# Chunk 0's results taken to rows of x on the chip, x of tile 1 in two loads, blank products in the opening

### What does this kernel compute?

```python
def _attn_ref(q, k, v, beta):           # 4 x 8 heads, 768 tokens, head_dim 48
    k_n = k / (np.linalg.norm(k, axis=-1, keepdims=True) + 1e-06)
    for t in range(S):
        y[:, :, t] = np.einsum('bhd,bhde->bhe', q[:, :, t], state)
        v_old = np.einsum('bhde,bhd->bhe', state, kt)
        state = state + bt[:, :, :, None] * np.einsum('bhd,bhe->bhde', kt, vt - v_old)
...
x = attn_out.transpose(0, 2, 1, 3).reshape(3072, 384)
h = np.maximum(x @ w_in, 0.0)           # w_in 384 x 2048
x = (h * h) @ w_out                     # w_out 2048 x 384
h = np.maximum(np.maximum(x @ w1, x @ w2), x @ w3)   # 384 x 768 each
out = h @ w_out2                        # 768 x 384
```

### What does the change do?

The values of chunk 0 are also copied from PSUM into a zeroed buffer (`padded`, in x_out's place), so that each product of `first_result` writes an exact piece of rows of x into one of three banks; ScalarE and VectorE then take x_hi and x_lo from these banks directly. S of chunk 0 moves behind the start of the feed. The weights' low parts are made a quarter of all three blocks at a time, and H waits for its quarter only. X of tile 1 is loaded in two halves. The chain of tile 1 starts at step 28 of the feed in place of 19. Blank products are issued in the opening: 16 in place of 10 ahead of X, 2 within T, and 4, 4 and 3 behind T, V and Y.

```diff
+        PIECES = [(0, 0, 0, 96), (1, 0, 96, 32), (1, 1, 0, 64), (2, 1, 64, 64), (2, 2, 0, 32), (3, 2, 32, 32), (3, 2, 64, 64)]
+        assert sum(p[3] for p in PIECES) == KM * P and NP // NB * 2 * D == KM * P
+        pad_at = [sum(p[3] for p in PIECES[:e]) for e in range(len(PIECES) + 1)]
+        zeroed = x_out[:, 0:NG * NB * pad_at[-1]]
+        padded = [zeroed[:, NG * NB * at:NG * NB * (at + p[3])].rearrange("p (g b m) -> p g b m", g=NG, b=NB)
+                  for at, p in zip(pad_at, PIECES)]
...
-            return [("X", 0), ("lo", 0), ("lo", 1), ("lo", 2), ("T", 0), ("V", 0), ("root", 1), ("Y", 0), ("S", 0)]
+            return [("X", 0), ("lo", 0), ("lo", 1), ("lo", 2), ("lo", 3), ("T", 0), ("V", 0), ("root", 1), ("Y", 0)]
         def chain_end():
-            return [("Q", 1), ("R", 1), ("V", 1), ("Y", 1), ("S", 1)]
+            return [("S", 0), ("Q", 1), ("R", 1), ("V", 1), ("Y", 1), ("S", 1)]
...
-        EARLY, SWITCH = 0, 19
+        EARLY, SWITCH = 0, 28
...
-                steps = merged(first, chain_end(), 2, 17) + merged(rest, chain(1), 0, len(rest) - 9) + [("x", 1)]
+                steps = merged(first, chain_end(), 2, 19) + merged(rest, chain(1), 0, len(rest) - 8) + [("x", 1)]
...
-                steps = merged(steps, chain(t + 1), 4 if t == 1 else 2, 27) + [("x", t + 1)]
+                steps = merged(steps, chain(t + 1), 5 if t == 1 else 2, 27) + [("x", t + 1)]
...
-        for point in ("X", "T", "V", "Y"):
+        for point in ("X", "T", "V"):
             BANKS[point, 0] = (0, 1)
-        BANKS["Q", 0] = BANKS["S", 0] = (2, 3)
+        BANKS["Q", 0], BANKS["Y", 0] = (2, 3), (2, 0, 1)
...
-                if w == ("x", 0):
-                    pe, opening = max(pe, 70.5), False
+                tile += what == "result"
+                if w in (("V", 0), ("Y", 0), ("x", 0)):
+                    pe = {"V": 55.0, "Y": 59.0, "x": 60.5}[what]
+                    opening = what != "x"
...
+        def padded_values(x):
+            rows = slice(CK * x, CK * x + CK)
+            for e, (n, k, row, count) in enumerate(PIECES):
+                at = 2 * D * n + D * x - P * k - row
+                first, end = max(0, -at), min(D, count - at)
+                if first < end:
+                    src = four[rows, 0:NG, 0:NP * D].rearrange("p g (n b d) -> p n g b d", n=NP // NB, b=NB)
+                    yield padded[e][rows, :, :, at + first:at + end], src[:, n, :, :, first:end]
+        N_PAD = [sum(1 for _ in padded_values(x)) for x in range(2)]
...
+            def x_load(t, to):
+                sp.wait_ge(st_y, N_ST * (2 * t - (to.stop < TT_)))
+                sp.wait_ge(h_p, NF if to.stop < TT_ else step0(t))
+                cols = slice(t * TT_ + to.start, t * TT_ + to.stop)
                 for k in range(KM):
-                    sp.dma_start(x_hi[:, k, :].bitcast(F32), xh_v[:, k, cols]).then_inc(ld_x[k], 16)
-                    sp.dma_start(x_lo[:, k, :].bitcast(F32), xl_v[:, k, cols]).then_inc(ld_x[k], 16)
+                    sp.dma_start(x_hi[:, k, to].bitcast(F32), xh_v[:, k, cols]).then_inc(ld_x[k], 16)
+                    sp.dma_start(x_lo[:, k, to].bitcast(F32), xl_v[:, k, cols]).then_inc(ld_x[k], 16)
...
+                    if i == 3:
+                        x_load(1, slice(0, HALF_T))
...
-                    x_load(i)
+                    x_load(i, slice(HALF_T if i == 1 else 0, TT_))
...
+            nc.gpsimd.memset(zeroed, 0.0).then_inc(pad_set, 1)
...
-            def weights(n):
-                src, raw, hi, lo = pieces[n]
-                pool.wait_ge(w_hi_set, n + 1)
-                for part in range(W_PARTS):
+            def weights(part):
+                for n in range(KM):
+                    src, raw, hi, lo = pieces[n]
+                    pool.wait_ge(w_hi_set, n + 1)
...
+                    ae.wait_ge(pad_set, 1)
+                    ae.wait_ge(v_p, 4)
+                    for dst, src in padded_values(0):
+                        copy(dst, src).then_inc(vp_set[0], 1)
+                    ae.wait_ge(vp_set[1], N_PAD[1])
...
+            def x_first_high():
+                for k in range(KM):
+                    ae.wait_ge(y_p, k + 1)
+                    copy(x_hi[:, k, 0:HALF_T], BANKS["Y", 0][k][:, 0:HALF_T]).then_inc(xh0_set, 1)
...
+            def values_padded():
+                ve.wait_ge(pad_set, 1)
+                ve.wait_ge(v_p, 4)
+                for dst, src in padded_values(1):
+                    nc.vector.tensor_copy(dst, src).then_inc(vp_set[1], 1)
+            def x_first_low():
+                for k in range(KM):
+                    ve.wait_ge(xh0_set, k + 1)
+                    nc.vector.tensor_tensor(x_lo[:, k, 0:HALF_T], BANKS["Y", 0][k][:, 0:HALF_T],
+                                            x_hi[:, k, 0:HALF_T].bitcast(F32), ALU.subtract).then_inc(xl0_set, 1)
...
+                    if r == 0 and j:
+                        free_bank((("Q", 0), 1))
+                        keep_busy(2, hid[0])
...
+            def first_result():
+                pe.wait_ge(m_set, 2)
+                for done, count in zip(vp_set, N_PAD):
+                    pe.wait_ge(done, count)
+                for k in range(KM):
+                    free_bank(BEFORE["Y", 0][k])
+                    for g in range(NG):
+                        for b in range(NB):
+                            col = CK * (NB * g + b)
+                            for e, (n, part, row, count) in enumerate(PIECES):
+                                if part == k:
+                                    last = mm(BANKS["Y", 0][k][row:row + count, col:col + CK], padded[e][:, g, b, :],
+                                              mt[:, g, NB * n + b, :])
+                    last.then_inc(y_p, 1 if k + 1 < KM else 2)
...
+                if i < NF and f % (NF // W_PARTS) == 0:
+                    pe.wait_ge(w_lo_set, KM * (f // (NF // W_PARTS) + 1))
+                if i == NF:
+                    pe.wait_ge(ld_x0, 64)
...
+                    if i == 0:
+                        pe.wait_ge(xl0_set, k + 1)
...
+                        pe.wait_ge(ld_x[k], 32 * t + 32)
...
+            OPENING_PAUSES = {"T": 4, "V": 4, "Y": 3}
...
-                    pe.wait_ge(inv_step, N_INV - 2)
-                    keep_busy(10)
+                    pe.wait_ge(inv_step, N_INV - 3)
+                    keep_busy(16)
...
+                if what in OPENING_PAUSES and i == 0:
+                    keep_busy(OPENING_PAUSES[what], hid[0])
```

More of the change, by code:

```diff
@@ L152, in build @@
         y_p, yh_set, yl_set, st_y = sem("y_p"), sem("yh_set"), sem("yl_set"), sem("st_y")
+        pad_set, vp_set, xh0_set, xl0_set = sem("pad_set"), [sem("v_padded_0"), sem("v_padded_1")], sem("xh0_set"), sem("xl0_set")
         st_y0_hi = [sem("st_first_y_hi_g0"), sem("st_first_y_hi_g1")]
         st_y0_lo = [sem("st_first_y_lo_g0"), sem("st_first_y_lo_g1")]
-        ld_x0, ld_x = [sem("ld_x0_first"), sem("ld_x0_second")], [sem(f"ld_x_{k}") for k in range(KM)]
+        ld_x0, ld_x = sem("ld_x0_second"), [sem(f"ld_x_{k}") for k in range(KM)]
         h_p, relu_set, g_set, gh_set, gl_set = sem("h_p"), sem("relu_set"), sem("g_set"), sem("gh_set"), sem("gl_set")
@@ L310, in vector_order @@
             on_ve = {"norm": 2.2, "X": 1.2, "T": 1.2, "Q": 1.4, "R": 1.1, "S": 1.1, "Y": 1.4, "weights2": 2.3, "split": 1.8}
-            out, todo, pe, ve, opening = [], [], 4.0, 4.0, True
+            out, todo, pe, ve, opening, tile = [], [], 4.0, 4.0, True, 0
             free = {}
@@ L315, in fill @@
                 nonlocal ve
-                while todo and free.get(todo[0][:3], 0) <= ve and ve + todo[0][3] <= until:
-                    ve += todo[0][3]
+                while todo and max(ve, free.get(todo[0][:3], 0)) + todo[0][3] <= until:
+                    ve = max(ve, free.get(todo[0][:3], 0)) + todo[0][3]
                     out.append(todo.pop(0)[:3])
@@ L348, in vector_order @@
                     free["gather", i // 2, 0] = pe + 1.6
-                if what in on_ve:
+                if what in on_ve or w == ("V", 0):
                     if what in us:
-                        fill(pe - (0.0 if opening else 1.0))
-                    ve = max(ve, pe) + on_ve[what]
-                    if w not in (("R", 0), ("Q", 0), ("T", 0)):
+                        fill(pe - (0.0 if opening else 0.2 if tile == 0 else 1.0))
+                    ve = max(ve, pe) + on_ve.get(what, 1.2)
+                    if w not in (("R", 0), ("Q", 0), ("T", 0)) and (what != "V" or i == 0):
                         out.append((what, i, 0))
@@ L370, in emptied @@
                     "R": [(r_set, 2 * n + half - 1)], "V": [(v_set, 2 * n + half + 1)],
-                    "S": [(s_set, 2 * n + half + 1)], "Y": [(yl_set, 2 * n + half + 1)]}[what]
+                    "S": [(s_set, 2 * n + half + 1)], "Y": [(yl_set, 2 * n + half - 1)] if n else [(xl0_set, half + 1)]}[what]
+        def padded_values(x):
[7 more added lines that the diff above has]
```

(83 more changed lines are left out.)

### What does the profiler show before the change?

The page is one execution under the profiler, slowest core; times in us unless marked ns, Lnnn a source line. Parts: engine busy times, 40 slices in busy tenths (PEclk is TensorE's granted clock), DMA queues, the critical chain, the costliest instruction groups (busy, mean ns, idle before and its releaser), DMA issues.

```text
span 898.0 us, 23071 instructions
## 1 busy us (share of the span) xinstructions
PE 850.4 (95%) x10240; PEld 726.4 (81%) x10240; DVE 425.3 (47%) x602; ACT 328.4 (37%) x572; POOL 186.3 (21%) x159
## 2 busy tenths in 40 slices
PE   4349899999999999999999999999999999999998
PEld 4339899888888888878888887888888888888887
DVE  6987757844675587358741102223232322323332
ACT  3334454454335434543444446542121212212111
POOL 1166533132213231323132223410000000000000
PEclk7568999999999999999999999999999999999999
DMA  9532425502451245124503055020020202010011
GB/s 298 183 90 64 125 82 153 177 2 86 129 162 52 82 128 167 36 82 134 172 24 95 11 186 196 0 96 11 1 71 0 71 1 72 1 36 0 7 30 36
DMA packets 51667, 75.16 MB, mean 84 GB/s; under 512 B 5616, under 2 KB 33136, under 8 KB 51184
## 3 DMA queue, kind: packets, MB, share of 16 engines
q1 hardware_dynamic: 49856, 72.80, 27.1%
q10 hardware_dynamic: 1712, 0.89, 0.4%
HBM read 54.79 MB, written 18.87 MB: 82 GB/s over the span
## 4 chain that ended last, share of the span: by engine, by line
PE 88%; DVE 6%; DMA 3%; POOL 1%; issue 1%; ACT 1%; SPq 0%; ACTq 0%; POOLq 0%; DVEq 0%
PE att L1055 48%; PE acc L1055 40%; DMA x_lo<-x_lo_scratch 1%; POOL act_lo L559 1%; DMA w_raw<-in_w 1%; DVE tt L927 1%; DVE tb L910 1%; DVE rw L906 1%; DMA qb<-in_k_t 0%; DVE tx L918 0%; DVE gb L831 0%; DMA ka<-in_k_t 0%; DVE gb L796 0%; DMA x_lo_scratch<-y_lo 0%; DVE rw L895 0%
## 5 line engine op out<-in xcount | busy, mean ns | idle before, releaser
L559 POOL TENSOR_TENSOR act_lo<-act,act_hi 128x512 fp32r<-128x512 f32 (+1 forms) x112 | 134.7, 1204 | 370.5 <-ACT act_hi L579 356.9
L579 ACT ACTIVATE act_hi<-act 128x512 fp32r<-128x512 f32 (+1 forms) x142 | 82.8, 583 | 209.7 <-DVE act L1041 118.4
L1041 DVE TENSOR_TENSOR act<-att,act 128x512 f32<-128x512 f32 x72 | 49.8, 692 | 177.9 <-PE att L1055 177.9
L1055 PE MATMUL acc<-act_hi,w_out_hi 128*128 128x512 f32 (+1 forms) x336 | 126.0, 375 | 1.0 <-POOL act_lo L559 0.5
L1055 PE MATMUL acc<-act_lo,w_out_hi 128*128 128x512 f32 (+1 forms) x336 | 121.3, 361 | 0.0
L1055 PE MATMUL acc<-act_hi,w_out_lo 128*128 128x512 f32 (+1 forms) x336 | 121.3, 361 | 0.0
L1055 PEld LDWEIGHTS acc<-act_hi,w_out_hi 128*128 128x128 f32 x336 | 63.8, 190 | 14.1 <-POOL act_lo L559 3.5
L1055 PE MATMUL att<-x_hi,w_in_hi 128*128 128x512 f32 (+1 forms) x168 | 63.3, 377 | 9.6 <-DMA x_lo<-x_lo_scratch 9.6
L1055 PEld LDWEIGHTS acc<-act_hi,w_out_lo 128*128 128x128 f32 x336 | 63.9, 190 | 9.7
L1055 PEld LDWEIGHTS acc<-act_lo,w_out_hi 128*128 128x128 f32 x336 | 63.9, 190 | 8.4
L668 ACT ACTIVATE act<-act 128x512 f32<-128x512 f32 (+1 forms) x112 | 63.9, 571 | 3.6
(11 more groups left out here) (124 smaller groups left out, 1511.6 us busy)
## 6 DMA issues: line engine op xcount, KB each, us to landing
kb<-in_k_t SPq DMA_DIRECT2D x26, 192.0 KB, 3.4
qb<-in_q_t SPq DMA_DIRECT2D x24, 192.0 KB, 3.5
bv<-in_v_tok SPq DMA_DIRECT2D x12, 384.0 KB, 3.0
kn<-in_k_tok SPq DMA_DIRECT2D x12, 384.0 KB, 3.9
x_hi_scratch<-y_hi SPq DMA_DIRECT2D x48, 96.0 KB, 2.2
x_scratch<-x_out SPq DMA_DIRECT2D x6, 768.0 KB, 3.7
out<-x_out SPq DMA_DIRECT2D x47, 96.0 KB, 2.2
x_lo_scratch<-y_lo SPq DMA_DIRECT2D x44, 96.0 KB, 2.2
```

The costliest lines, as they stand in the source:

```text
L559: nc.gpsimd.tensor_tensor(slot(act_lo, i), slot(act, i), slot(act_hi, i).bitcast(F32), ALU.subtract).then_inc(gl_set, 1)
L579: return nc.scalar.activation(dst, src, ACT.Copy, scale=scale)
L1041: nc.vector.tensor_tensor(a, hid2[(3 * i + j) % 4][:, :], a, ALU.max).then_inc(max_set, 1)
L1055: return nc.tensor.matmul(dst, lhsT, rhs, start=start, stop=stop)
```

### How long did it take before?

| | |
|---|---|
| median of 3 runs | 899.33 us (898.94 to 899.6) |
| profiled execution | 899.78 us, span 898.0 us |
| TensorE busy | 850.4 us, 95% |
| VectorE, ScalarE, GpSimd busy | 425.3, 328.4, 186.3 us |
| mean granted clock of TensorE | 0.968 of full |
| chain that ended last | PE 88%, DVE 6%, DMA 3% |

### What was expected?

TensorE, busy 95% of the span, was taken to bound the kernel from the first hidden product on. The terms 5.5 - 1.2 + 1 + 2 + 1 - 1 gave 7.3 us gained, so 892.0 us, range 888.5 to 895.5.

### Did it help?

The edit saved 1.1% of the run time.

The changed kernel takes 888.42 us (median of 7 runs, 887.52 to 894.28) against 899.09 us before in the same rounds. The ratio is 0.9894 (95% interval 0.9874 to 0.9914), about 9.5 us faster. The profiled execution took 887.52 us.

The account below looks back on a forecast made before the run.

Parts of the forecast that it names:

- Start of the feed near 61.5: Opening: with the scratch trip removed, the feed starts near 61.5 us, not 67.02; 5.5 us gained.
- The copies of the values, six on ScalarE: Opening, after chunk 0's values end at 54.2: eleven small copies, six on ScalarE, need about 2.1 us, until 56.4.
- The 28 results products: Opening: 28 products of 128 rows replace 64 small ones of 1.96 us; estimated 0.16 us each, 4.5 us, until 60.9.
- S of chunk 0 in the stream: S of chunk 0, 2.3 us in the opening, moves into the stream: about 1.2 us lost at full clock.
- Clock at the start of the feed: Feed's start, at clock 0.50 before: denser products and blanks give back 1 of roughly 2.5 us.
- X of tile 1: Chain 1's first product waited 2.35 us for VectorE; coming nine feed steps later, 2 us of it is gone.
- x of tile 1: Tile 1's first product waited 1.9 us for x; with half the bytes late, 1 us is gained.
- Packed chain 1: Chain 1 packed into 28 steps where it had 36; its dependent pieces may wait: 1 us lost.
- the other side: VectorE is behind with tile 1's inverse; packed chain waits at X, T and each state: near 902 us; slower 0.05.
- its two terms: In the case near 902 us, packed chain waiting on VectorE: 5.5 us given back and 3 us more.

### Why was the prediction right in its direction and size, and where its steps missed?

The forecast was 892.0 us, range 888.5 to 895.5, faster with a chance of 0.90. The measured ratio of 0.9894 on 899.33 us is 889.8 us. The median of the changed kernel's seven runs is 888.42, a tenth under the low end; two later sets of the same instructions gave 892.19 and 892.45, and all fifteen executions have a median of 891.6. By the three ratios (0.9894, 0.9916, 0.9903) the gain is 7.6 to 9.5 us, where 7.3 was forecast.

**The cause.** The kernel became faster because TensorE lost its idle waits and the half clock behind them: the wait of 7.7 us for chunk 0's x to come back from DRAM, the 2.35 us of X of tile 1 for VectorE, and the 1.9 us for x of tile 1. This took two things together. Results kept on the chip start the feed earlier, at 60.8 to 66.2 us in the profiles of the changed kernel against 67.0 before. The new plan of the chains, with VectorE's order fitted to it, lets that head start through. With the plan and x in halves alone, and the results still over the scratch, the kernel took 896.31 us, 3.8 us faster than before by its ratio of 0.9958; so these give four tenths to half of the gain, and the results' way with the blanks, S moved and the weights by quarters gives the rest, whose shares no run separates. With the results on the chip but chain 1 started at step 19 again it took 899.95 us, no gain at all, and with the planner's room ahead of a chain piece back at 1.0 us from 0.2 it took 906.07 us, 13 to 15 us more than the changed kernel by their ratios. The planner's room for VectorE is the largest single lever that was tried here.

- **Start of the feed near 61.5, 5.5 us gained.** It is what the first profile shows, by parts that missed both ways. The copies of the values, six on ScalarE, were put at 2.1 us and took 1.1 (five on VectorE took 1.3), so the results products began at 55.9 and not 56.4. The 28 results products were put at 4.5 us and took 5.0; the row of before that was read as 64 products is 32, with two records each. But the step took one opening for all executions. In another execution of the same kernel these products ran at half clock for 7.55 us, and the feed started at 66.2, a gain of 0.9 us. The changed kernel's times go from 887.5 to 894.3 us, and this is a part of that spread: the two profiled executions with short openings took 887.5, the one with the long opening 893.1.
- **The trip that was left out.** The Trainium skill, "DMA: Bandwidth & Descriptors", on where the 2 us of a transfer go, puts most of this fixed part in the confirmation that the last byte has landed. No run here splits a transfer into its parts. In the kernel before, the stores of chunk 0's results landed 2.3 and 3.1 us after their issue (medians of the high and the low parts) and the loads 3.4 and 2.9 us after theirs. A load stood behind its store, so the low part's 3.1 and 2.9 us are most of the wait of 7.7 us.
- **S of chunk 0 in the stream, 1.2 us lost.** It took 1.6.
- **Clock at the start of the feed, 1 us gained of 2.5.** Mis-sized, and both ways: the granted clock over the first 5 us went from 0.50 to 1.00, all of 2.5 us, in the short opening; in the long one it is still 0.50 for 3.4 us. Without the 13 blanks the feed started at half clock and the kernel took 893.39 us.
- **X of tile 1, 2 of its 2.35 us gained.** The wait went entirely. The step left out the 1.7 us at half clock behind it (granted 0.57 over 106 to 110 us).
- **x of tile 1, 1 of 1.9 us gained.** The wait went entirely, and 1.5 us at half clock behind it too. With one load in the changed kernel the wait was 1.15 us, in place of none, and no half clock followed. In the kernel before it was 1.9 us, with only the start of chain 1 moved there 1.6 us, and with 24 blanks ahead of its feed 1.0 us. So its size varies with one load too, and how much of it the earlier chain took is not shown.
- **Packed chain 1, 1 us lost.** Wrong: nothing was lost, since no piece of chain 1 waited. But the reason why is a part of the change that the forecast never spoke of and that the diff above leaves out, the 0.2 us of room for VectorE in tile 0 in place of 1.0. Moving the start of chain 1 alone, in the kernel before, took 905.13 us: X of tile 2 waited 3.7 us. So the mechanism that was named for the other side, VectorE behind with the inverse, was real, and larger than it was priced: near 902 us, where its two terms on top of 892.0 give 900.5, and 906.07 us was measured with the old room. It was named at tile 1's inverse; it strikes at tile 2's as well. It did not come true in the changed kernel because VectorE's order had been changed with the plan.

That the total came out so close is in part luck. In the short opening the sum left out 3.2 us of half clock behind two waits, 1.5 us at the feed's start and 1.2 us of the waits themselves, and took off 1 us for the packed chain that did not come; against these stood 0.4 us more for S and a new wait of 0.6 us for w_out's low part. The span fell by 12.3 us, 5 us more than forecast. In the long opening 4.6 us of the head start were missing, and the span fell by 6.6 us. The forecast knew of neither form, and the measured gain, made up of both, lies between them.

### What carries over to other kernels?

A wait on a saturated engine cost twice here: the wait itself and the slower clock behind it. Read the granted clock of the next ten microseconds before pricing one, and count only the part behind the wait as lost work. A head start for the engine that sets the end is worth only what the helper engines can follow: when an order is moved, look at where the helper's own long task begins (here the norm of tile 2, at 131 to 142 us in the profiles where its X did not wait, at 151 and 155 us where it did), and refit its order in the same step, since each part alone may lose. And when a change lifts the clock in an opening with short pauses, profile it several times: the one profile may show the luckier opening.

### What did the runs show of the hardware that was not expected?

- The same opening, instruction for instruction, came out with the 28 results products in 4.8 to 5.0 us or in 7.55 us, by whether the granted clock was back at 1.00 ahead of them or early in them, or only behind them. What decides this the runs do not show: between 50 and 55 us TensorE was busy 4.6 of the 5 us (at a granted clock of 0.50) in one short form and 2.4 (at 1.00) in the other, and 2.7 (at 0.75) in the long one.
- Waits of 3.7, 3.7, 5.2 and 8.0 us for VectorE each came with 10.2 us at a granted clock of 0.50. The clock fell while the wait was still on and rose 7.4 to 8.9 us behind it, although TensorE was then busy with hardly a gap. A wait of 2.35 us was followed by 3.4 us at 0.50 in the kernel before, and one of 2.3 us by 6.8 us in the run with 24 blanks ahead of the feed. The waits for x of tile 1, each split in two by products, were followed by 3.4 us in one case (1.9 us of wait) and by none in three (1.6, 1.15 and 1.0 us).
- At half clock the three blank products between the results and the feed took 1.3 us from their start to the feed's, at full clock 0.7, so filling a pause costs more when the clock has not come back.
